# Where the steps of a decay chain stand on VectorE, where the variance square stands on ScalarE, and how early the inverse squares are taken

## The chip, the cores and the metric

One core of one Trainium2 chip. The metric is the device time of the program in microseconds (us); the kernel before took 1195.03 us in the median of 3 runs (1194.54 to 1195.67). PE is TensorE, DVE is VectorE, ACT is ScalarE, POOL is GpSimd, SP is the queue that issues most DMAs.

## The reference

Three stages follow one another on 4 batches of 768 positions, 8 heads of width 48.

```python
# 1: a recurrence over the positions, per head, with complex decays a
scale = np.minimum(mag, 0.999) / (mag + 1e-06)           # mag = |a|
new_re = ar * S_re - ai * S_im;  new_im = ar * S_im + ai * S_re
S_re, S_im = new_re + k[t] (outer) v[t], new_im;  y[t] = q[t] @ S_re
# 2: x = y as 3072 tokens of 384
h = x @ w_in;  e = np.exp(h - max(h));  solu = h * e / (sum(e) + 1e-9)
ln = (solu - mean) / np.sqrt(var + 1e-06) * g_ln;  x = ln @ w_out
# 3: a mixture of 8 experts, the best 2 of noisy logits for each token
out[token] += weight * (np.maximum(x @ w1[e], 0) @ w2[e])
```

All matrices are float32. Each product of stages 2 and 3 is made of three matmuls on parts of float32 (a rounded high part and the rest as a low part).

## The kernel before, in words

The positions are cut into 6 chunks of 128 (c = 0 to 5); a chunk and a batch (b = 0 to 3) make a tile, 24 in all. Every engine has its own program with a function `body(c, b, n)`, called for n = 0 to 28; I call one such call step n. So chunk c is prepared for and used in steps 4c to 4c + 3, and b is n modulo 4. Step n works on four tiles at once, at different depths: tile n (weighing and rotating q and k), tile m = n - 1 (scores, output y), tile i = n - 2 (hidden layer, softmax, LayerNorm) and tile j = n - 3 (second product, gate logits). After step 28 come 62 expert slots (stage 3), which the change does not touch.

The order of the work on each engine is written out by hand; engines wait for each other through semaphores. On DVE a step is: copy the logits `lg`; the low part of z, `zl`; in some steps a `norm` of the decays; the row maximum `nmax` of the hidden layer in `bank`; softmax on `z`; the state; `weigh` (q and k times the inverse `rc`); the products `kp`; the low part of x, `xl`; the products `qp`. PE multiplies `xh` and `xl` with the input weights (the 24 "hidden" matmuls, L1431) in step n after DVE's `xl` of step n - 1. ACT copies `zh`, `kt` and `wide`, copies the scores to `at`, takes exp of `z`, copies `x`, `x2t`, centres `z`, copies `xh`. At the end of the step it squares the centred `z` into `squared` with a sum in `mv` (L892). POOL makes from this sum `rstd` in two small operations (L644, L647), which the copy of `x` needs a step later.

Beside this the decays of later chunks are prepared. DVE builds the running products `cum` of chunk c + 1 during chunk c: `products_start` and then 63 dependent operations (`product_op`: 45 of 128x192 in the chain and 18 of 128x384 in the carries), which `fill` puts between other operations, so that they stand where DVE has to wait for itself. How many are made by the end of each step is a table, `PRODUCTS`. Two chunks ahead ACT takes squares, logs and `scale` of the magnitudes (L708 to L727) in the single buffer `magnitude`; POOL adds between them (`m2` L560 between squares and logs, `zsum` L564 between logs and scale); DVE applies `scale` in `norm` (L1038). When the chain is complete ACT takes its squares (`inverse_squares`, L737 and L738), DVE adds them (`f2`), ACT takes Ln and Exp (`inverse`, L743 and L745) and DVE makes `rc` by a Newton step. At b = 3, behind the loads of q and k (which wait for `qp`), SP issues 18 DMAs that spread `cum`, `md` and `rc` to spare partitions; `weigh` (L1070) of the next step waits for the last of them.

Of the kernel before, what the change touches and what calls it, by code (L numbers as in the profile page):

```python
# [17 lines left out]
C = S // P  # L18
# [69 lines left out]
def solu_moe_program(nc, q, k, v, a_re, a_im, w_in, w_out, g_ln, w_gate, w_noise, noise, w1, w2, out):  # L88
# [3 lines left out]
    with ExitStack() as ctx:  # L92
# [244 lines left out]
        PRODUCTS = ((0, 20, 53, 63), (12, 40, 57, 63))  # L337
# [361 lines left out]
        def _(act):  # L699
# [93 lines left out]
            def body(c, b, n):  # L793
# [8 lines left out]
                if has(j):  # L802
                    act.wait_ge(st_mm, j + 1)
                    wait(act, x2_mm, j)
                    nc.scalar.activation(zh[:].rearrange("p c t -> p (c t)"),
                                         bank[:, 2:4, :].rearrange("p b x -> p (b x)"), ACT.Copy).then_inc(zt_hi, 1)
                if 0 <= m < LIVE:
# [25 lines left out]
                if starting:  # L833
                    neg(2 * c + 2)
                    neg(2 * c + 3)
                if b == 1 and ahead:
                    squares(2 * c + 4)
                if b == 2 and ahead:
                    scale(2 * c + 4)
                if b == 3 and ahead:  # L840
                    logs(2 * c + 5)
                if has(m):
# [32 lines left out]
                if b == 3 and prep:  # L875
                    inverse(2 * c + 2)
# [47 lines left out]
        def _(dve):  # L924
# [221 lines left out]

            def body(c, b, n):
# [3 lines left out]


                share = PRODUCTS[c > 0][b] if prep else 0
                made = [PRODUCTS[c > 0][b - 1] if prep and b else 0]
                first_one = c == 0 and b == 1
                waiting = first_one

                def fill(count=1):

                    for k_ in range(made[0], min(share, made[0] + count)):  # L1160
# [69 lines left out]
                if b == 0 and 0 < c < C - 1:  # L1230
                    products_start(c + 1)
# [15 lines left out]
                if first_one:  # L1247
# [3 lines left out]
                fill(3)  # L1251
                if has(i):
# [4 lines left out]
                    fill()  # L1257
                    dve.wait_ge(solu_step, s0 + 1)
                    V.reciprocal(esum[:, 2:3], esum[:, 1:2]).then_inc(solu_step, 1)
                    fill()  # L1260
# [5 lines left out]
                    fill()  # L1266
# [16 lines left out]
                fill(10)  # L1283
# [7 lines left out]
                fill(share - made[0])  # L1291
# [343 lines left out]
```

## Time and profile before

| | |
|---|---|
| median of 3 runs | 1195.03 us |
| the profiled execution | 1196.79 us, span 1195.0 us |
| mean granted TensorE clock | 0.949 of full |
| PE busy | 1036.7 us (87%) |
| DVE busy | 887.2 us (74%) |
| ACT busy | 618.1 us (52%) |
| POOL busy | 468.4 us (39%) |
| steps 0 to 28 | end at about 630 us |

The span is counted from the first to the last instruction of the profiled execution, all row times from its start. In a timeline row the first number is the start and the second the duration; "[1.21 <-ACT xh L889]" says that the engine had been idle for 1.21 us and what released it. Line numbers are those of the kernel before.

### The profile page before, as it was taken

To read this page: it belongs to the slowest core of one execution; us is meant where nothing else is said; L and a number is where in the kernel's file an instruction comes from. 1 tells how busy PE (TensorE), PEld (TensorE's weight loads), DVE (VectorE), ACT (ScalarE), POOL (GpSimd) and SP (SyncE) were. 2 spreads that over 40 slices of the span, in tenths; PEclk is the share of its full clock that TensorE was granted. 3 is DMA by queue.
4 is the path that set the end of the run, shared out by engine and by line. 5 is a ranking of instruction groups with operands and counts; after the bars stand their busy time and mean duration, and the time that the engine had idled before them with its cause. 6 is when DMAs were issued, how large, how long until landed. Compare 5 with 4: busy or idle time off the path is not lost.

```text
span 1195.0 us, 21893 instructions
## 1 busy us (share of the span) xinstructions
PE 1036.7 (87%) x7866; PEld 979.6 (82%) x7866; DVE 887.2 (74%) x1729; ACT 618.1 (52%) x967; POOL 468.4 (39%) x417
## 2 busy tenths in 40 slices
PE   0036898998898899989947999999999999999996
PEld 0035797897797798878847999999999999999996
DVE  6888989988989989845554776776767777677672
ACT  6354555754754745534533555555555555555551
POOL 4122232443543533344532434434543543453442
PEclk9987899898899899989977999999999999999998
DMA  9420130230130121211406676776667667676640
GB/s 255 154 78 21 44 104 27 58 96 28 55 100 27 47 55 38 58 34 54 126 15 212 215 252 227 247 241 231 248 225 263 248 217 248 216 253 221 218 152 1
DMA packets 85980, 167.51 MB, mean 140 GB/s; under 512 B 18566, under 2 KB 57696, under 8 KB 85872
## 3 DMA queue, kind: packets, MB, share of 16 engines
q1 hardware_dynamic: 72432, 137.71, 35.9%
q0 software_dynamic: 13440, 28.40, 6.5%
q8 instruction: 63, 1.03, 0.4%
q14 instruction: 45, 0.37, 0.1%
HBM read 148.83 MB, written 21.92 MB: 143 GB/s over the span
## 4 chain that ended last, share of the span: by engine, by line
PE 61%; DVE 3%; issue 2%; ACT 1%; DMA 1%; POOL 0%; POOLq 0%; another core or an unknown queue 0%; DVEq 0%; ACTq 0%; SPq 0%
PE bank L1387 22%; PE bank L1567 22%; PE bank L1431 4%; PE bank L1479 4%; PE bank L1378 3%; PE bank L1453 2%; PE bank L1491 1%; PE bank L1497 1%; PE bank L1511 1%; PE bank L1468 0%; DVE zl L1212 0%; DVE w1l L1098 0%; DVE turn L999 0%; DMA xg<-xs,mine 0%; PE bank L1407 0%
## 5 line engine op out<-in xcount | busy, mean ns | idle before, releaser
L911 ACT ACTIVATE hh<-bank 128x256 fp32r<-128x256 f32 x248 | 95.3, 384 | 255.8 <-PE bank L1387 254.8
L1387 PE MATMUL bank<-sxh,w1h 128*128 128x256 f32 x744 | 212.0, 285 | 2.1 <-DVE sxl L1337 2.1
L1387 PE MATMUL bank<-sxh,w1l 128*128 128x256 f32 x744 | 210.3, 283 | 0.0
L1387 PE MATMUL bank<-sxl,w1h 128*128 128x256 f32 x744 | 210.0, 282 | 0.0
L1356 DVE SCALAR_TENSOR_TENSOR hl<-bank,hh 128x256 fp32r<-128x256 f32 x248 | 104.8, 423 | 120.1 <-ACT hh L911 110.0
L681 POOL DMA_INDIRECT out<-yo,mine x62 | 78.0, 1259 | 276.8 <-DVE yo L1349 267.4
L1567 PE MATMUL bank<-w2h,hh 128*128 128x384 f32 x496 | 167.2, 337 | 0.0
L1567 PE MATMUL bank<-w2l,hh 128*128 128x384 f32 x496 | 166.6, 336 | 0.0
L1567 PE MATMUL bank<-w2h,hl 128*128 128x384 f32 x496 | 166.4, 335 | 0.0
L1387 PEld LDWEIGHTS bank<-sxh,w1h 128*128 128x128 f32 x744 | 140.6, 189 | 2.5 <-DVE sxl L1337 2.5
L1387 PEld LDWEIGHTS bank<-sxh,w1l 128*128 128x128 f32 x744 | 141.5, 190 | 0.0
L1387 PEld LDWEIGHTS bank<-sxl,w1h 128*128 128x128 f32 x744 | 141.0, 190 | 0.0
L1104 DVE TENSOR_TENSOR w2l<-raw,w2h 128x768 fp32r<-128x768 f32 x124 | 118.6, 958 | 27.7 <-ACT w2h L755 27.7
L1098 DVE TENSOR_TENSOR w1l<-raw,w1h 128x1024 fp32r<-128x1024 f32 x93 | 113.4, 1222 | 20.2 <-ACT w1h L750 16.7
L1431 PE MATMUL bank<-wi_hi,xh 112*128 112x512 f32 x192 | 84.3, 439 | 28.0 <-issue 24.4
L755 ACT ACTIVATE w2h<-raw 128x768 fp32r<-128x768 f32 x124 | 103.5, 837 | 0.0
L750 ACT ACTIVATE w1h<-raw 128x1024 fp32r<-128x1024 f32 x93 | 97.6, 1052 | 0.0
L620 POOL TENSOR_SCALAR_AFFINE_SELECT at<-at 128x1024 f32<-128x1024 f32 x24 | 27.0, 1126 | 176.4 <-ACT at L845 176.4
L845 ACT ACTIVATE at<-bank 128x1024 f32<-128x1024 f32 x24 | 24.6, 1024 | 138.1 <-PE bank L1453 138.1
L660 POOL DMA_INDIRECT xg<-xs,mine x62 | 86.2, 1390 | 24.5 <-issue 15.6
L1567 PEld LDWEIGHTS bank<-w2h,hh 128*128 128x128 f32 x496 | 94.4, 190 | 0.2 <-DVE hl L1356 0.2
L1567 PEld LDWEIGHTS bank<-w2l,hh 128*128 128x128 f32 x496 | 94.3, 190 | 0.0
(196 smaller groups left out, 2445.7 us busy)
## 6 DMA issues: line engine op xcount, KB each, us to landing
raw<-in_w SPq DMA_DIRECT2D x62, 1536.0 KB
ar<-in_a_re SPq DMA_DIRECT2D x6, 768.0 KB, 4.6
turn<-in_a_im SPq DMA_DIRECT2D x6, 768.0 KB, 6.3
qk<-in_q SPq DMA_DIRECT2D x48, 96.0 KB, 2.3
qk<-in_k SPq DMA_DIRECT2D x48, 96.0 KB, 2.4
out<-wide SPq DMA_DIRECT2D x9, 512.0 KB, 11.8
vt<-in_v SPq DMA_DIRECT2D x24, 192.0 KB, 2.6
xs<-x SPq DMA_DIRECT2D x24, 192.0 KB, 2.7
```

Of the source, the lines that this page charges most:

```text
L660: nc.gpsimd.indirect_dma_start(xg[par][:, u, :], None, xs, bass.IndirectOffsetOnAxis(ap=mine[k][:, u, 0:1], axis=0), bounds_check=NTOK - 1 ...
L681: nc.gpsimd.indirect_dma_start(out, bass.IndirectOffsetOnAxis(ap=mine[k][:, u, 0:1], axis=0), yo[par][:, u, :], None, bounds_check=NTOK - ...
L750: nc.scalar.activation(w1h[par][:, cc, :], raw1[:, cc, :], ACT.Copy).then_inc(w1_hi, 1)
L755: nc.scalar.activation(w2h[par][:, W2C * j:W2C * (j + 1), :], raw2[:, W2C * j:W2C * (j + 1), :], ACT.Copy).then_inc(w2_hi, 1)
L911: nc.scalar.activation(hh[:, f % NH, :], bank[:, f % 2, 0:CAP], ACT.Relu).then_inc(hh_done, 1)
L1098: V.tensor_tensor(w1l[par][:, cc, :], raw1[:, cc, :], w1h[par][:, cc, :].bitcast(F32), ALU.subtract).then_inc(w1_lo, 1)
L1104: V.tensor_tensor(w2l[par][:, cut, :], raw2[:, cut, :], w2h[par][:, cut, :].bitcast(F32), ALU.subtract).then_inc(w2_lo, 1)
L1356: V.scalar_tensor_tensor(out=hl[:, f % NH, :], in0=bank[:, f % 2, 0:CAP], scalar=0.0, in1=hh[:, f % NH, :].bitcast(F32), op0=ALU.max, op1= ...
L1387: ins = MM(dst, stationary[a_](cc), moving[b_](cc), start=(n_ == 0), stop=(n_ == len(terms) - 1))
L1431: ins = MM(bank[:, 4 + half, :], (xh, xl)[a_][0:PR, cc, :], (wi_hi, wi_lo)[b_][0:PR, cc, 512 * half:512 * half + 512], start=(k_ % (3 * NP ...
L1479: ins = MM(bank[:, 0, 0:DM], (zh, zl)[a_][:, cc, :], (wo_hi, wo_lo)[b_][:, cc, :], start=(k_ == 0), stop=(k_ == len(x_terms) - 1))
L1567: ins = MM(bank[:, Y_BANK[par] + u, 0:DM], a_[:, f % NH, rows], b_[par][:, f, :], start=(f == 0 and k_ == 0), stop=(f == FC - 1 and k_ == 2))
```

## The change

Three things are moved. Every operation of before is still there; what changes is where it stands.

1. The table `PRODUCTS` goes. `made` runs on over a chunk, `products_start` stands behind `nmax` in steps with b = 0, and the number of chain operations at each place is fixed. For c > 0, ahead of `nmax` / from `nmax` to the state / ahead of `xl` / at the step's end: before 6 / 6 / 0 / 0 (b = 0), 12 / 7 / 9 / 0 (b = 1), 7 / 7 / 3 / 0 (b = 2), 6 / 0 / 0 / 0 (b = 3); after 0 / 6 / 4 / 0, 16 / 7 / 4 / 0, 10 / 7 / 4 / 0, 5 / 0 / 0 / 0. In chunk 0, before 20 in step 1, 7 ahead of `nmax` of step 2 and 10 ahead of that of step 3; after 7, 22 and 23.
2. On ACT the square of the centred `z` for a tile moves from the end of step n to step n + 1, ahead of the copy of the scores.
3. On ACT the logs of b = 1 and the inverse squares of b = 3 move from behind exp to ahead of the copy of the scores, and the two `inverse` calls one place later each (the end of b = 3, and behind `zh` of the next b = 0).

```diff
@@ ScalarE, body @@
+                if b == 0 and 0 < c < C:
+                    inverse(2 * c + 1)
                 if 0 <= m < LIVE:
                     act.wait_ge(kt_mm, m + 1)
...
+                if has(j):
+                    act.wait_ge(centred, j + 1)
+                    nc.scalar.activation(squared[:], z[:], ACT.Square, accum_out=mv[j % 2][:, 2:3]).then_inc(var_done, 1)
                 if b == 1 and ahead:
                     squares(2 * c + 4)
+                    logs(2 * c + 4)
                 if b == 2 and ahead:
                     scale(2 * c + 4)
                 if b == 3 and ahead:
                     logs(2 * c + 5)
+                if b == 3 and prep:
+                    inverse_squares(2 * c + 2)
+                    inverse_squares(2 * c + 3)
                 if has(m):
                     act.wait_ge(a_mm, m + 1)
...
-                if b == 1 and ahead:
-                    logs(2 * c + 4)
                 if b == 2 and ahead:
                     squares(2 * c + 5)
-                if b == 3 and prep:
-                    inverse_squares(2 * c + 2)
-                    inverse_squares(2 * c + 3)
...
-                if has(i):
-                    act.wait_ge(centred, i + 1)
-                    nc.scalar.activation(squared[:], z[:], ACT.Square, accum_out=mv[i % 2][:, 2:3]).then_inc(var_done, 1)
                 if b == 3 and prep:
-                    inverse(2 * c + 3)
+                    inverse(2 * c + 2)
@@ VectorE, body @@
-        PRODUCTS = ((0, 20, 53, 63), (12, 40, 57, 63))
+                starting = prep and (first_one or b == 0 and c > 0)
+                begun = prep and (b > 0 or c > 0)
+                waiting = not prep or b == 0 or first_one
...
-                if not waiting:
-                    fill(2)
+                if b == 3 and prep:
+                    fill(CHAIN + CARRY)
                 if n <= T:
                     gate()
                 if not waiting:
-                    fill((4, 10, 5, share)[b])
+                    fill((0, 16, 22 if c == 0 else 10, 0)[b])
...
-                fill(10)
+                if begun:
+                    fill(4)
                 if has(m):
                     dve.wait_ge(xt_hi, m + 1)
...
-                fill(share - made[0])
```

Three places in the order of the instructions, in chunk 3. First DVE in step 13 (b = 1), from the products `kp` to the low part `xl`; `ct_98`, `ct_99` are the chain's two temporaries, `cum_73` the running products of chunk 4. Before:

```order
L1093 TENSOR_TENSOR kp<-cum_74,qk 128x8x64 x2
L982 TENSOR_TENSOR ct_99<-cum_73,turn 128x192
L985 TENSOR_TENSOR cum_73<-ct_98,ct_99 128x2x48x2
L977 TENSOR_TENSOR ct_98<-cum_73,ar_69 128x192
L982 TENSOR_TENSOR ct_99<-cum_73,turn 128x192
L985 TENSOR_TENSOR cum_73<-ct_98,ct_99 128x2x48x2
L977 TENSOR_TENSOR ct_98<-cum_73,ar_69 128x192
L982 TENSOR_TENSOR ct_99<-cum_73,turn 128x192
L985 TENSOR_TENSOR cum_73<-ct_98,ct_99 128x2x48x2
L977 TENSOR_TENSOR ct_98<-cum_73,ar_69 128x192
L1287 TENSOR_TENSOR xl<-bank,xh 112x512
```

After:

```order
L1091 TENSOR_TENSOR kp<-cum_74,qk 128x8x64 x2
L975 TENSOR_TENSOR ct_98<-cum_73,ar_69 128x192
L980 TENSOR_TENSOR ct_99<-cum_73,turn 128x192
L983 TENSOR_TENSOR cum_73<-ct_98,ct_99 128x2x48x2
L975 TENSOR_TENSOR ct_98<-cum_73,ar_69 128x192
L1286 TENSOR_TENSOR xl<-bank,xh 112x512
```

Nine chain operations stood between `kp` and `xl`, now there are four.

Then ACT around the start of step 14 (b = 2), from `xh` of step 13 to exp of step 14; the row on `magnitude` is `scale`. Before:

```order
L889 ACTIVATE xh<-bank 112x512
L892 ACTIVATE squared,mv_113<-z 128x1024
L805 ACTIVATE zh<-bank 128x1024
L810 ACTIVATE kt<-bank 128x768
L821 ACTIVATE wide<-state 64x8x48 x2
L727 ACTIVATE magnitude<-magnitude 128x768
L845 ACTIVATE at<-bank 128x1024
L855 ACTIVATE z,esum<-bank,nmax 128x1024
```

After:

```order
L890 ACTIVATE xh<-bank 112x512
L804 ACTIVATE zh<-bank 128x1024
L811 ACTIVATE kt<-bank 128x768
L822 ACTIVATE wide<-state 64x8x48 x2
L839 ACTIVATE squared,mv_113<-z 128x1024
L726 ACTIVATE magnitude<-magnitude 128x768
L853 ACTIVATE at<-bank 128x1024
L863 ACTIVATE z,esum<-bank,nmax 128x1024
```

The square into `squared` stood ahead of `zh`, now it stands behind `wide` and right ahead of `scale`.

Last ACT in step 15 (b = 3), from softplus or the logs on; four rows on `magnitude` are the logs, the rows `ar_69<-cum_73` and `turn<-cum_73` the inverse squares. Before:

```order
L717 ACTIVATE magnitude<-magnitude,tiny 128x768
L719 ACTIVATE magnitude<-magnitude 128x768
L721 ACTIVATE magnitude<-magnitude 128x768
L722 ACTIVATE magnitude<-magnitude,tiny 128x768
L845 ACTIVATE at<-bank 128x1024
L850 ACTIVATE dd<-dd 128x4
L855 ACTIVATE z,esum<-bank,nmax 128x1024
L737 ACTIVATE ar_69<-cum_73 128x6x128
L738 ACTIVATE turn<-cum_73 128x6x128
L737 ACTIVATE ar_69<-cum_73 128x6x128
L738 ACTIVATE turn<-cum_73 128x6x128
```

After:

```order
L839 ACTIVATE squared,mv_112<-z 128x1024
L716 ACTIVATE magnitude<-magnitude,tiny 128x768
L718 ACTIVATE magnitude<-magnitude 128x768
L720 ACTIVATE magnitude<-magnitude 128x768
L721 ACTIVATE magnitude<-magnitude,tiny 128x768
L736 ACTIVATE ar_69<-cum_73 128x6x128
L737 ACTIVATE turn<-cum_73 128x6x128
L736 ACTIVATE ar_69<-cum_73 128x6x128
L737 ACTIVATE turn<-cum_73 128x6x128
L853 ACTIVATE at<-bank 128x1024
L858 ACTIVATE dd<-dd 128x4
L863 ACTIVATE z,esum<-bank,nmax 128x1024
```

The square stands ahead of the logs, and the inverse squares ahead of the copy `at`, where they stood behind exp (`z,esum`).

## Rows read from the trace of the kernel before

**Rows 1.** Busy time by stretches: chunk 3 and chunk 4.
```profile
core 0: us, PE busy (x) PEld busy (x) DVE busy (x) ACT busy (x) POOL busy (x), PEclk, DMA share, GB/s
332.00:423.00 91.00, 83.47 (x700) 74.24 (x699) 82.84 (x190) 53.14 (x79) 39.81 (x36) 0.92 0.22 60
423.00:502.00 79.00, 76.81 (x709) 69.12 (x708) 70.05 (x171) 40.02 (x63) 31.48 (x32) 1.00 0.17 46
```

**Rows 2.** Timeline of DVE, steps 12 to 16: start, duration, idle before.
```profile
344.21 0.69 DVE L1287 TENSOR_TENSOR xl<-bank,xh 112x512 fp32r<-112x512 f32 x1 [1.21 <-ACT xh L889]
...
367.97 0.68 DVE L1287 TENSOR_TENSOR xl<-bank,xh 112x512 fp32r<-112x512 f32 x1
...
370.98 0.95 DVE L1038 TENSOR_TENSOR ar<-ar,magnitude 128x768 f32<-128x768 f32 x1
...
376.12 1.23 DVE L1243 TENSOR_REDUCE nmax<-bank 128x1 f32<-128x1024 f32 x1 [0.44 <-PE bank L1431]
...
390.13 0.16 DVE L1205 COPY lg<-bank 128x16 f32<-128x16 f32 x1
...
400.14 1.21 DVE L1243 TENSOR_REDUCE nmax<-bank 128x1 f32<-128x1024 f32 x1
...
404.00 1.28 DVE L1263 SCALAR_TENSOR_TENSOR z<-z,esum,bank 128x1024 f32<-128x1024 f32 x1 [0.61 <-issue]
...
412.34 1.28 DVE L1084 TENSOR_TENSOR qp<-cum,qk 128x512 f32<-128x512 f32 x2
...
430.89 0.42 DVE L1070 TENSOR_TENSOR qk<-qk,rc 128x256 f32<-128x256 f32 x1 [0.71 <-DMA rc<-rc]
```

**Rows 3.** Timeline of PE, first hidden matmul of step 14.
```profile
368.75 0.47 PE L1431 MATMUL bank<-wi_hi,xh 112*128 112x512 f32 x1 [4.21 <-issue]
```

**Rows 4.** Chain and carry operations by line: ns least/median/most, starts, forms.
```profile
L977 DVE TENSOR_TENSOR ct<-cum,ar x90: 347/359/1879, 24.0 to 458.3; 128x192 f32<-128x192 f32 x90
L999 DVE TENSOR_TENSOR turn<-cum x72: 542/550/2061, 39.8 to 478.1; 128x384 f32<-128x384 f32 x72
```

**Rows 5.** Timeline of ACT, steps 13 to 15.
```profile
362.51 1.06 ACT L892 ACTIVATE squared<-z 128x1024 f32<-128x1024 f32 x1
...
365.28 1.05 ACT L821 ACTIVATE wide<-state 64x384 f32<-64x384 f32 x2
366.81 0.84 ACT L727 ACTIVATE magnitude<-magnitude 128x768 f32<-128x768 f32 x1 [0.47 <-POOL magnitude L564]
...
391.39 0.23 ACT L791 ACTIVATE spl<-spl 128x32 f32<-128x32 f32 x1
392.78 0.94 ACT L717 ACTIVATE magnitude<-magnitude,tiny 128x768 f32<-128x768 f32 x1 [1.16 <-POOL magnitude L560]
...
401.58 1.12 ACT L855 ACTIVATE z<-bank,nmax 128x1024 f32<-128x1024 f32 x1 [3.49 <-DVE nmax L1246]
...
402.68 0.83 ACT L737 ACTIVATE ar<-cum 128x768 f32<-128x768 f32 x1
```

**Rows 6.** POOL's operations by line: ns least/median/most, starts, forms.
```profile
L644 POOL TENSOR_SCALAR rstd<-mv x24: 192/647/2472, 112.2 to 605.4; 128x1 f32<-128x1 f32 x24
L647 POOL TENSOR_TENSOR rstd<-rstd,mhalf x24: 549/588/1292, 112.7 to 605.7; 128x1 f32<-128x1 f32 x24
L564 POOL TENSOR_TENSOR magnitude<-magnitude x8: 1875/1918/2062, 89.6 to 396.4; 128x768 f32<-128x768 f32 x8
```

**Rows 7.** Timeline of DVE and ACT, steps 2, 3 and 19.
```profile
102.64 1.23 DVE L1243 TENSOR_REDUCE nmax<-bank 128x1 f32<-128x1024 f32 x1 [0.45 <-PE bank L1431]
...
133.19 1.11 ACT L855 ACTIVATE z<-bank,nmax 128x1024 f32<-128x1024 f32 x1 [3.83 <-DVE nmax L1246]
...
493.40 0.69 DVE L1287 TENSOR_TENSOR xl<-bank,xh 112x512 fp32r<-112x512 f32 x1 [0.76 <-ACT xh L889]
```

**Rows 8.** The chain that ended last: start, us, what (steps 20 and 21).
```profile
512.48 4.29 issue
516.77 8.53 PE bank L1431 x24
...
536.89 5.68 PE bank L1431 x24
```

More of the change, by code:

```diff
@@ L874, in body @@
                     nc.scalar.activation(x2[par][:], bank[:, 0, 0:DM], ACT.Copy, scale=rstd[par][:, 1:2]).then_inc(x2_evac, 1)
-                if b == 3 and prep:
-                    inverse(2 * c + 2)
                 if has(j):
@@ L1145, in positions @@
                     V.tensor_tensor(gw[:, :, 1], gw[:, :, 0], dd[:, 1, from_:], ALU.mult).then_inc(w_step, 1)
+            made = [0]
             def body(c, b, n):
@@ L1150, in body @@
                 prep = c + 1 < C
-                share = PRODUCTS[c > 0][b] if prep else 0
-                made = [PRODUCTS[c > 0][b - 1] if prep and b else 0]
                 first_one = c == 0 and b == 1
-                waiting = first_one
+                starting = prep and (first_one or b == 0 and c > 0)
+                begun = prep and (b > 0 or c > 0)
+                waiting = not prep or b == 0 or first_one
                 def fill(count=1):
-                    for k_ in range(made[0], min(share, made[0] + count)):
+                    for k_ in range(made[0], min(CHAIN + CARRY, made[0] + count)):
                         product_op(c + 1, k_)
@@ L1229, in body @@
                     norm(2 * c + 3)
-                if b == 0 and 0 < c < C - 1:
-                    products_start(c + 1)
                 if b == 2 and c + 2 < C:
                     norm(2 * c + 4)
-                if not waiting:
-                    fill(2)
+                if b == 3 and prep:
+                    fill(CHAIN + CARRY)
                 if n <= T:
@@ L1246, in body @@
                     V.tensor_scalar(nmax[:, 1:2], nmax[:, 0:1], -1.0, None, ALU.mult).then_inc(max_step, 1)
-                if first_one:
+                if starting:
+                    made[0] = 0
                     products_start(c + 1)
@@ L1250, in body @@
                     state_decays(c + 1)
-                fill(3)
+                if begun:
+                    fill(3)
                 if has(i):
@@ L1256, in body @@
                     V.tensor_scalar(esum[:, 1:2], esum[:, 0:1], 1e-9, None, ALU.add).then_inc(solu_step, 1)
-                    fill()
+                    fill(begun)
                     dve.wait_ge(solu_step, s0 + 1)
                     V.reciprocal(esum[:, 2:3], esum[:, 1:2]).then_inc(solu_step, 1)
-                    fill()
+                    fill(begun)
                     apart(dve, (solu_step, s0 + 2), (rstd_done, 2 * (i - 1)))
@@ L1265, in body @@
                                            op1=ALU.mult, accum_out=mv[par][:, 0:1]).then_inc(solu_step, 1)
-                    fill()
+                    fill(begun)
                     dve.wait_ge(solu_step, s0 + 3)
@@ L1282, in body @@
                     norm(2 * c + 5)
-                fill(10)
+                if begun:
+                    fill(4)
                 if has(m):
```

## The prediction, made before the changed kernel ran

> **What bounds the kernel now.** I read the busy time by stretches first. In the stretch 332 to 423 us, the 91 us of steps 12 to 15 (chunk 3), DVE is busy 82.84 us and PE 83.47; in the 79 us behind it (chunk 4, in which the magnitudes are no longer prepared) DVE falls to 70.05 and PE runs at its full clock [rows 1]. Chunks 0 to 3 are thus set by DVE and by what it waits for, chunk 4 by PE. Everything behind 634 us (the expert slots) is the same code with the same buffers, and I give it no change. So the question is what one chunk of four steps costs.
>
> Then I read DVE's timeline of chunk 3 as a chain of marks. In step 13 the low part of x, `xl`, starts at 367.97, and PE idled 4.21 us for it ahead of the hidden matmuls of step 14 [rows 2, 3]. The norm starts at 370.98, `nmax` at 376.12 (after 0.44 of waiting for PE), `lg` of step 15 at 390.13, `nmax` of step 15 at 400.14, `z` at 404.00, `qp` at 412.34, and the `rc` product of step 16 at 430.89, which waited 0.71 for a DMA [rows 2]. The last interval matters: the SP queue starts its loads and its 18 spreading DMAs only when `qp` is done (412.34 + 1.28), and the `rc` product comes 17.3 us later, with DVE idle at its end. The spread is thus a floor: what DVE saves between those two points is lost, and what delays `qp` of step 15 delays the next chunk one for one.
>
> **The change part by part.** A chain step costs 0.36 us (a carry 0.55), but up to 1.9 or 2.1 where a POOL addition runs beside it [rows 4].
>
> *DVE's chain in step 13.* 16 steps instead of 12 stand ahead of `nmax` (+1.4 us), 4 instead of 9 ahead of `xl` (-1.8 us), and POOL's sum, which now comes later, no longer stretches one of the nine (-1.5 us, the 1.9 of a stretched one less 0.36). On ACT the square, the wait for POOL's addition and the four logs now stand ahead of the copy of the scores. The logs take 3.5 us, the sum before them 1.9 and the square 1.25; ACT had some 4 us idle there, so exp starts about 2.5 us later. Half of that was idle or stretched time on DVE, so I put `kp` of step 13 at +1.0 (ends +0.3 and +2.5). Step 12 adds 4 chain steps ahead of `xl` (1.4 us), of which the 1.21 us that it waited for `xh` [rows 2] is cover: +0.2, contained in that 1.0. `xl` of step 13 then starts at 1.0 - 1.8 - 1.5 = -2.3, and PE's idle time shrinks from 4.21 to about 1.
>
> *The norm of step 14.* It needs `scale` on ACT, which needs POOL's sum. Before, the square was done at 363.6 (1.06 us and the 0.2 for reading its sum out), the sum followed, and scale ran at 366.81 with 0.47 us of waiting [rows 5]. Now the square stands behind the copies of `kt` and `wide`. These end at 366.33 [rows 5], +1.0 is 367.3; square 1.25 gives 368.6; POOL's two small operations 0.65 and 0.59 give 369.8 (the first took 0.19 to 2.47) [rows 6]; the sum 1.92 gives 371.8 [rows 6]; scale 0.84 and two handovers 372.8 [rows 5]. The norm starts 1.8 later than at 370.98 (ends +1.3 and +3.7), while DVE stands ready 2.3 earlier: it idles some 4 us. What was won at `xl` is gone, and PE, done early, waits.
> Behind the norm come 10 chain steps instead of 7: +1.1. `nmax` of step 14 waited 0.44 for PE and no longer does. 1.8 + 1.1 - 0.4 = +2.5, and 0.5 for POOL's select and state products, which now run beside these steps: +3.0. From there to `xl` one more carry stands (+0.55), and 0.8 of waiting and stretching goes: `xl` of step 14 and `lg` right behind it (390.13) at +2.7.
> The Trainium skill (SBUF — State Buffer, "Who interferes with whom") says that a VectorE operation with two SBUF inputs and a GpSimd one that reads SBUF block each other fully. By that rule the 10 steps could lose most of the 4 us that select and state products last, some 2 us a chunk more than I take. The trace bears out the mechanism (a chain step of 1.88 beside an addition) but not always its full size.
>
> *ACT in step 15, the dearest place.* Before, the copy of the scores waited for PE, exp waited 3.49 us for `nmax`, and the inverse squares (four of 0.83 that overlap a little, 3.0 us) [rows 5] ran behind exp. Now, from `lg` at 392.8: softplus ends 1.5 us after it as before [rows 2, 5], 394.3; square 395.6; POOL's two operations 396.9; its addition 398.9; four logs 3.5 us, 402.4; inverse squares 3.0, 405.5; copy of the scores 1.0, 406.5; exp at 406.6 instead of 401.58. The addition could start early before because the square lay a step back; the logs waited 1.16 us for it [rows 5] and will wait about 3. `nmax` is no later than now: DVE has 5 chain steps instead of 6 and the gate behind them. So exp is bound by ACT and 5.0 later, of which the 0.61 us that `z` idles [rows 2] may cover a part: `z` at +4 (ends +1.5, with POOL quick and nothing stretched, and +6). From `z` to `qp` nothing changes, and from `qp` the spread's 17.3 us lead to the next chunk. The newton steps move by some 2 us but have several us of cover in that queue, whose `rc` part is issued last. I take +3.8 for each of chunks 1, 2 and 3: 11.4 us.
>
> *Chunk 0.* ACT's logs ahead of the scores' copy of step 1 hold back the selection, `xh` and `xl`, and 22 chain steps instead of 7 stand ahead of `nmax` of step 2 at 102.64, which now waits for PE [rows 7]. In all there are two more steps ahead of it and some 3.5 us of idle time; in step 3 the inverse squares wait for the end of the chain, which ends just ahead of `nmax`, and put 3.0 + 1.0 us where 1.4 stood ahead of exp at 133.19 [rows 7]. Against that stand fewer stretched steps: +3.6 (ends +1 and +6).
>
> *Chunk 4.* No logs and no sums are left. ACT has some 5 us idle ahead of the copy in step 19, which hides square and inverse squares. `xl` there waited 0.76 for `xh` [rows 7], behind inverses that now come later: -0.8 (ends -2 and +1).
>
> Steps 20 to 28 hold only the moved square, beside PE's matmuls: 0.
>
> *Sum:* 11.4 + 3.6 - 0.8 = +14.2 on the profiled execution's 1196.8, 1211.0. That execution is 1.8 above the median of the runs (1195.0), so the forecast for the median is 1209.
>
> **The rivals.**
> *Faster: the new waits stay covered.* POOL makes four sums of some 1.9 us a chunk [rows 6], and each can stretch a DVE operation by 1.5 [rows 4], 6 us of DVE's 82.84; the change puts more chain steps where POOL is idle. If POOL's two small operations take 0.2 and 0.6 and the chain from square to logs fits behind PE's matmuls, half of that (3 us a chunk) stays won in chunks 0 to 3, 12 us: 1183. It decides where scale starts before 368.7, when DVE becomes ready, and the copy of step 15 before about 402. Against it: my sum of the ACT chain misses both by about 4 us.
> A part of this is the clock. After an idle of 4.29 us the 24 hidden matmuls took 8.53 us at the lower granted level of 1.2 GHz, in the next step 5.68 at 2.4 [rows 8]. Removing 3 us of idle and 2.9 of slow matmuls in step 14 would be worth up to 6 us in each of chunks 0 to 3, if PE set the end there.
> The Trainium skill (TensorE: Matmul & The Clock Gate, Part 1) has the clock fall when the array was idle and rise after sustained work. By that rule the gain is real for PE; it is spent in waiting for DVE all the same.
> *No change: gains and losses cancel.* The shorter wait for `xl` and the fewer stretched operations weigh as much as the delayed exp: 1195.
> *Slower still: PE's clock falls at a new place.* In step 14 PE idles ahead of the x2 transposes and again ahead of the hidden matmuls of step 15. If these then take 2.9 us longer and carry the chain, three chunks add 8 us: 1217.
>
> **How the numbers follow.** The main case has 0.62, the faster rival 0.20, no change 0.08, the still slower one 0.10. A measurement of this kernel tells about 0.2% (2.4 us) from no change. That gives faster 0.20, same 0.08, slower 0.72. With the ends of the terms the main case alone runs from 1199 to 1218. Most of the faster rival and the cases beyond 1219 are left out of the range: 1190 to 1219.
>
> **What would show it.** In the profile after: DVE idle of 3 to 5 us ahead of the norm of steps 6, 10 and 14, released by scale on ACT; ACT's first log in step 15 waiting about 3 us for POOL; exp of step 15 coming directly behind the copy of the scores, with no wait for `nmax`; PE's idle time ahead of the hidden matmuls of step 14 falling from 4.2 to about 1; the distance from the `rc` product of step 12 to that of step 16 growing from 90 to about 94 us; the 17.3 us from `qp` to the `rc` product unchanged. The prediction is wrong if the norm waits less than 1 us, if exp still waits for `nmax` in step 15, or if that distance of 90 us shrinks.

## The result, and the profile after

The changed kernel took 1215.76 us in the median of 4 runs (1214.47 to 1220.54), the kernel before 1194.78 in 4 runs beside it (1193.41 to 1195.67): a ratio of 1.0184 [1.0153, 1.0215], slower by some 21 us. The forecast was 1209, in the range 1190 to 1219. The profiled execution took 1216.96 us, its span is 1215.2, the mean granted clock 0.94 of full.

First the page of the changed kernel, its part on busy time (us, share of the span, instructions):

```profile
PE 1043.0 (86%) x7866; PEld 982.7 (81%) x7866; DVE 876.0 (72%) x1729; ACT 622.9 (51%) x967; POOL 442.7 (36%) x417
```

DVE does the same 1729 instructions in 11 us less than before (887.2), and POOL is busy 26 us less (468.4), while the span is 20 us longer: the same operations are stretched less, and DVE waits 31 us more in all. Then busy time by stretches, from the first `rc` product of chunk 3 to that of chunk 4, and on to that of step 20, of the kernel before:

```profile
340.90:430.90 90.00, 82.47 (x691) 73.64 (x690) 82.28 (x189) 53.14 (x79) 40.11 (x37) 0.92 0.21 60
430.90:513.90 83.00, 79.39 (x725) 71.11 (x723) 67.19 (x163) 44.22 (x70) 32.51 (x35) 1.00 0.17 47
```

and of the changed one (columns as in [rows 1]):

```profile
356.20:452.30 96.10, 84.40 (x667) 73.96 (x667) 78.92 (x189) 52.74 (x78) 34.01 (x37) 0.88 0.20 56
452.30:532.60 80.30, 78.17 (x716) 69.85 (x714) 70.61 (x170) 43.05 (x66) 29.96 (x33) 1.00 0.18 48
```

Chunk 3 lasts 6.1 us longer, and DVE is idle for 17.2 of its 96.1 us where it was for 7.7 of 90.0. Counted in the same way, by the `rc` products at the starts of steps 4, 8, 12, 16 and 20, the changed kernel is late by 4.0, 10.1, 15.3, 21.4 and 18.7 us: chunk 0 cost 4.0, chunks 1 to 3 cost 6.1, 5.3 and 6.0, chunk 4 gave back 2.7, step 20 another 1.3. From step 21 to the end of the tiles the shift stays at 17.4. The other 2.8 us of the span lie in the last tiles' end and the expert slots, which are the same code. The twelve kernels of the experiments have that code too, and their profiles are 0.1 to 3.4 us longer there than the one before, so I count it as spread between executions.

Where the 6.0 us of chunk 3 come from, DVE's timeline shows, to be read against [rows 2]: 

```profile
356.20 0.43 DVE L1068 TENSOR_TENSOR qk<-qk,rc 128x256 f32<-128x256 f32 x1 [3.55 <-DMA rc<-rc]
...
381.39 0.69 DVE L1286 TENSOR_TENSOR xl<-bank,xh 112x512 fp32r<-112x512 f32 x1
...
388.99 0.96 DVE L1036 TENSOR_TENSOR ar<-ar,magnitude 128x768 f32<-128x768 f32 x1 [4.50 <-ACT magnitude L726]
...
391.20 0.36 DVE L983 TENSOR_TENSOR cum<-ct,ct 128x192 f32<-128x192 f32 x1
391.60 1.24 DVE L975 TENSOR_TENSOR ct<-cum,ar 128x192 f32<-128x192 f32 x1
392.76 1.00 DVE L980 TENSOR_TENSOR ct<-cum,turn 128x192 f32<-128x192 f32 x1
393.80 0.89 DVE L983 TENSOR_TENSOR cum<-ct,ct 128x192 f32<-128x192 f32 x1
394.72 1.05 DVE L975 TENSOR_TENSOR ct<-cum,ar 128x192 f32<-128x192 f32 x1
...
397.49 1.22 DVE L1239 TENSOR_REDUCE nmax<-bank 128x1 f32<-128x1024 f32 x1
...
409.99 0.17 DVE L1203 COPY lg<-bank 128x16 f32<-128x16 f32 x1
...
416.94 1.22 DVE L1239 TENSOR_REDUCE nmax<-bank 128x1 f32<-128x1024 f32 x1
...
425.04 0.15 DVE L1254 TENSOR_SCALAR esum<-esum 128x1 f32<-128x1 f32 x1 [5.17 <-ACT z L863]
...
426.00 1.28 DVE L1261 SCALAR_TENSOR_TENSOR z<-z,esum,bank 128x1024 f32<-128x1024 f32 x1 [0.61 <-DVE esum L1257]
...
434.34 1.28 DVE L1082 TENSOR_TENSOR qp<-cum,qk 128x512 f32<-128x512 f32 x2
...
452.26 0.43 DVE L1068 TENSOR_TENSOR qk<-qk,rc 128x256 f32<-128x256 f32 x1 [1.51 <-issue]
```

I cut both timelines at the same marks and subtract:

| chunk 3, us | before | after | difference |
|---|---|---|---|
| `rc` product of step 12 to the norm of step 14 | 30.12 | 32.79 | +2.67 |
| norm to `nmax` of step 14 | 5.14 | 8.50 | +3.36 |
| `nmax` of step 14 to that of step 15 | 24.02 | 19.45 | -4.57 |
| `nmax` to `z` of step 15 | 3.86 | 9.06 | +5.20 |
| `z` of step 15 to the `rc` product of step 16 | 26.89 | 26.26 | -0.63 |

The sum is +6.03. (The third line holds the same 16 chain operations as before, with less waiting and stretching.) DVE waits at two places that it did not wait at before: 4.50 us ahead of the norm, and 5.17 for exp. Between norm and `nmax` nobody waits, but four of the ten chain operations take 0.89 to 1.24 us instead of 0.36 (+2.7), beside POOL. PE's idle time ahead of the hidden matmuls of step 14, 4.21 before [rows 3], is gone there, and PE waits for the copy of x instead (timeline of PE):

```profile
402.46 0.90 PE L1376 MATMUL bank<-ident,x 128*128 128x128 f32 x3 [5.19 <-ACT x L877]
```

ACT's timeline in steps 14 and 15, against [rows 5]:

```profile
384.00 1.06 ACT L839 ACTIVATE squared<-z 128x1024 f32<-128x1024 f32 x1
...
388.12 0.84 ACT L726 ACTIVATE magnitude<-magnitude 128x768 f32<-128x768 f32 x1 [2.97 <-POOL magnitude L563]
390.34 1.03 ACT L853 ACTIVATE at<-bank 128x1024 f32<-128x1024 f32 x1 [1.38 <-PE bank L1451]
...
412.36 1.05 ACT L839 ACTIVATE squared<-z 128x1024 f32<-128x1024 f32 x1
...
416.46 0.94 ACT L716 ACTIVATE magnitude<-magnitude,tiny 128x768 f32<-128x768 f32 x1 [2.97 <-POOL magnitude L559]
...
419.88 0.83 ACT L736 ACTIVATE ar<-cum 128x768 f32<-128x768 f32 x1
...
422.82 1.00 ACT L853 ACTIVATE at<-bank 128x1024 f32<-128x1024 f32 x1
...
423.82 1.10 ACT L863 ACTIVATE z<-bank,nmax 128x1024 f32<-128x1024 f32 x1
```

Both squares are followed by an idle time of 2.97 us, in which POOL makes `rstd` and the sum (timeline of POOL, against [rows 6]):

```profile
385.44 0.19 POOL L643 TENSOR_SCALAR rstd<-mv 128x1 f32<-128x1 f32 x1 [8.38 <-ACT squared L839]
385.71 0.57 POOL L646 TENSOR_TENSOR rstd<-rstd,mhalf 128x1 f32<-128x1 f32 x1
386.27 1.82 POOL L563 TENSOR_TENSOR magnitude<-magnitude 128x768 f32<-128x768 f32 x1
...
391.53 1.09 POOL L619 TENSOR_SCALAR_AFFINE_SELECT at<-at 128x1024 f32<-128x1024 f32 x1 [3.45 <-ACT at L853]
392.60 0.95 POOL L588 TENSOR_TENSOR st<-state,md 128x384 f32<-128x384 f32 x1
393.51 0.96 POOL L590 TENSOR_TENSOR st<-state,md 128x384 f32<-128x384 f32 x1
394.55 1.01 POOL L593 TENSOR_TENSOR state<-st,st 128x384 f32<-128x384 f32 x1
```

POOL was idle for 8.38 us before `rstd`, so the sum did not wait for POOL: it waited for the square, behind which POOL's queue had it. The select and the three state operations are those beside which the four chain operations of 391.60 to 395.77 are stretched: each of the four ends 0.2 us behind one of POOL's (392.84, 393.76, 394.69 and 395.77 behind 392.62, 393.55, 394.47 and 395.56). In step 15 the copy `at` and exp follow the inverse squares without a gap; exp no longer waits for `nmax`.

Last the chain that ended last around step 20, against [rows 8] (start, us, what):

```profile
533.30 2.17 issue
535.47 7.32 PE bank L1429 x24
...
554.35 5.72 PE bank L1429 x24
```

The idle time of PE fell from 4.29 to 2.17 and the 24 hidden matmuls from 8.53 to 7.32 us.

### The profile page after: what moved, and what is told of

The parts are those of the page before. It is cut to its first block, busy times and chain, and to the rows that moved or that the text cites. A ratio compares the mean times of both kernels' runs of the same rounds, so it can differ in the third digit from the quotient of the medians.

```text
span 1215.2 us, 21893 instructions
## 1 busy us (share of the span) xinstructions
PE 1043.0 (86%) x7866; PEld 982.7 (81%) x7866; DVE 876.0 (72%) x1729; ACT 622.9 (51%) x967; POOL 442.7 (36%) x417
## 4 chain that ended last, share of the span: by engine, by line
PE 56%; issue 1%; DVE 1%; DMA 1%; ACT 0%; POOL 0%; POOLq 0%; another core or an unknown queue 0%; DVEq 0%; ACTq 0%; SPq 0%
PE bank L1385 22%; PE bank L1565 21%; PE bank L1429 3%; PE bank L1477 3%; PE bank L1376 3%; PE bank L1451 1%; PE bank L1489 1%; PE bank L1495 1%; PE bank L1509 0%; DVE w1l L1096 0%; DMA xg<-xs,mine 0%; PE bank L1466 0%; DMA tags<-tag,idx 0%; DVE zl L1210 0%; PE bank L1405 0%
## 5 line engine op out<-in xcount | busy, mean ns | idle before, releaser
L1102 DVE TENSOR_TENSOR w2l<-raw,w2h 128x768 fp32r<-128x768 f32 x124 | 118.5, 958 | 27.8 <-ACT w2h L754 27.8
L1376 PE MATMUL bank<-ident,kp 128*128 128x128 f32 x160 | 32.6, 371 | 73.5 <-DVE kp L1091 73.5
L1565 PEld LDWEIGHTS bank<-w2h,hl 128*128 128x128 f32 x496 | 93.4, 188 | 0.0
```

What stands on the lines that cost most here:

```text
L1102: V.tensor_tensor(w2l[par][:, cut, :], raw2[:, cut, :], w2h[par][:, cut, :].bitcast(F32), ALU.subtract).then_inc(w2_lo, 1)
L1376: ins = nc.tensor.transpose(out_, in_, ident[:])
L1565: ins = MM(bank[:, Y_BANK[par] + u, 0:DM], a_[:, f % NH, rows], b_[par][:, f, :], start=(f == 0 and k_ == 0), stop=(f == FC - 1 and k_ == 2))
```

## The experiments

Each was timed in three rounds beside the kernel before (1194.78, 1194.23 and 1195.86 us in the three groups). The indented text ahead of each result is what was expected before the run. A name in brackets is what the run is called below.

### Each part alone on the kernel before

**The chain's new places alone** (chain_alone; all of DVE's part, ACT as before).

```diff
-        PRODUCTS = ((0, 20, 53, 63), (12, 40, 57, 63))
...
-                    fill((4, 10, 5, share)[b])
+                    fill((0, 16, 22 if c == 0 else 10, 0)[b])
...
-                fill(10)
+                if begun:
+                    fill(4)
```

> DVE's part of the change alone (where the 63 chain operations stand, and products_start behind nmax); ACT as before. Theory A (the late square is what costs; the chain's new places cost little without it): the norm of step 14 does not wait for scale, xl of step 13 comes about 2 us earlier, three more steps ahead of nmax of step 14; 1190 to 1197. Theory B (the chain's new places cost by themselves, because ten steps of b = 2 now meet POOL's select and state products, 2.7 us a chunk in the changed kernel): 1200 to 1205, with nmax of step 14 at least 3 us later against the rc product of step 12.

Measured: 1193.03 us (1188.84 to 1196.38), ratio 0.9991 [0.9977, 1.0005]. This lies in the range of theory A, but not by its reason: the norm, which was not to wait, waits 2.2, 2.2 and 1.4 us in steps 6, 10 and 14. The wait is mostly covered: behind the chunk's first `rc` product the norm starts 1.0 us later than before in chunk 1, 0.1 earlier in chunk 2 and 0.7 earlier in chunk 3 (29.38 us, before 30.12).

**The square alone** (square_alone).

```diff
@@ ScalarE, ahead of the copy of the scores @@
+                if has(j):
+                    act.wait_ge(centred, j + 1)
+                    nc.scalar.activation(squared[:], z[:], ACT.Square, accum_out=mv[j % 2][:, 2:3]).then_inc(var_done, 1)
@@ end of the step @@
-                if has(i):
-                    act.wait_ge(centred, i + 1)
-                    nc.scalar.activation(squared[:], z[:], ACT.Square, accum_out=mv[i % 2][:, 2:3]).then_inc(var_done, 1)
```

> The variance square one step on, nothing else. Theory A: POOL's sum comes behind the square, so norm of steps 6, 10 and 14 waits 3 us or more for scale, and the logs of b = 3 wait about 3 us for POOL; exp of b = 3 keeps some of its 3.5 us of cover. About +2 us in each of three chunks: 1199 to 1205. Theory B: the square costs little alone: 1193 to 1197.

Measured: 1190.39 us (1187.33 to 1191.82), ratio 0.9962 [0.9947, 0.9977]: a gain, below both ranges expected. ACT waits for the sum as in the whole change (2.96 us ahead of `scale` in step 14), but the norm is still in time. DVE's timeline of step 14:

```profile
367.06 0.96 DVE L1038 TENSOR_TENSOR ar<-ar,magnitude 128x768 f32<-128x768 f32 x1 [2.27 <-ACT magnitude L727]
...
371.65 1.22 DVE L1243 TENSOR_REDUCE nmax<-bank 128x1 f32<-128x1024 f32 x1
```

The norm is 29.76 us behind the `rc` product of step 12 (337.30), and `nmax` 4.59 behind the norm, with all seven operations in between unstretched and no wait for PE's bank.

**The logs of b = 1 alone** (logs_alone).

```diff
                     squares(2 * c + 4)
+                    logs(2 * c + 4)
...
-                if b == 1 and ahead:
-                    logs(2 * c + 4)
```

> The logs of b = 1 ahead of the scores' copy, nothing else. They take 3.5 us where ACT was idle for 4 us, behind a wait of about 1 us for POOL's addition. Theory A: exp of step 13 at most 1 us later, in three chunks, and in step 1 xh comes about 4 us later; 1194 to 1200. If the logs are what costs in the changed kernel: 1203 or more.

Measured: 1192.0 us (1189.54 to 1193.69), ratio 0.9973 [0.9961, 0.9985], 2 us below the range expected; the norm does not wait.

**The inverse squares and inverse calls alone** (inv_alone).

```diff
+                if b == 0 and 0 < c < C:
+                    inverse(2 * c + 1)
...
+                if b == 3 and prep:
+                    inverse_squares(2 * c + 2)
+                    inverse_squares(2 * c + 3)
...
-                if b == 3 and prep:
-                    inverse_squares(2 * c + 2)
-                    inverse_squares(2 * c + 3)
...
-                    inverse(2 * c + 3)
+                    inverse(2 * c + 2)
```

> The inverse squares ahead of the scores' copy and the two inverse calls one place later, nothing else. Theory A: exp of b = 3 waited 3.5 us for nmax, so 3.0 us ahead of the copy are nearly covered there, and the copy of x comes 3 us earlier, which takes PE's wait of 3 us away; 1192 to 1198. Theory C (the inverse squares by themselves hold up exp in b = 3 and with it qp and the spread): about +3 us in each of chunks 0 to 4, 1205 to 1210.

Measured: 1192.5 us (1187.36 to 1198.18), ratio 0.9977 [0.9956, 0.9998]. In its profile exp of step 15 does not wait for `nmax` any more: the wait of 3.49 us [rows 5] had covered the four squares, and exp starts 1.0 us earlier in chunk 3 than before (59.75 us behind the `rc` product of step 12, before 60.72). `z` is 1.6 us later there all the same, for another reason: POOL's select and state operations now fall beside DVE's small operations between `nmax` and `z`, of which four take 0.78 to 1.09 us, where they took 0.17 to 0.21 before.

None of the four costs anything. Added up, their ratios would make -1.0% (12 us off); together they cost 1.8%. So some 33 us are made by parts meeting each other, and the next runs ask which.

### The whole change with one part put back

**The square back at the step's end** (square_back).

```diff
-                if has(j):
-                    act.wait_ge(centred, j + 1)
-                    nc.scalar.activation(squared[:], z[:], ACT.Square, accum_out=mv[j % 2][:, 2:3]).then_inc(var_done, 1)
...
+                if has(i):
+                    act.wait_ge(centred, i + 1)
+                    nc.scalar.activation(squared[:], z[:], ACT.Square, accum_out=mv[i % 2][:, 2:3]).then_inc(var_done, 1)
```

> The changed kernel with the variance square at the step's end again. The four parts alone came out at 1190 to 1193, so the loss of 21 us is in how they act together. Theory A (the square behind wide and ahead of scale and the logs makes POOL's sums late, and each of the other parts needs these sums earlier): without it the norm waits 2 us instead of 4.5, the logs of b = 3 about 1 us instead of 3, and the loss is gone: 1188 to 1200. Theory D (inverse squares and logs ahead of the copy are too much for ACT whatever the square does): 1206 or more.

Measured: 1196.61 us (1194.43 to 1197.84), ratio 1.0021 [1.0011, 1.0032]. Of the 21 us 19 are gone.

**The logs back behind exp** (logs_back).

```diff
-                    logs(2 * c + 4)
...
+                if b == 1 and ahead:
+                    logs(2 * c + 4)
```

> The changed kernel with the logs of b = 1 behind exp again. They are what ACT does ahead of exp of steps 5, 9 and 13; their move cost at most 2 us a chunk there. Theory A: 1207 to 1213, most of the loss stays, because norm and the logs of b = 3 stay late. Theory D: 1200 to 1206.

Measured: 1214.01 us (1210.99 to 1215.71), ratio 1.0162 [1.0143, 1.0181]. That is 1 us beyond the range of theory A. The medians differ by 2 us from the whole change, and the two intervals overlap. The norm waits longer (5.0 to 5.9 us): the logs now stand behind exp and ahead of the copy of x, and the square of the next step starts later, by 0.7, 0.2 and 1.5 us in chunks 1 to 3, as does the norm. What they cost is in chunk 0: its 4.0 us are gone here (-0.2), while chunks 1 to 3 cost 6.7, 5.3 and 7.1 us.

**The inverse squares and inverse calls back** (inv_back).

```diff
-                if b == 0 and 0 < c < C:
-                    inverse(2 * c + 1)
...
-                    inverse_squares(2 * c + 2)
-                    inverse_squares(2 * c + 3)
...
+                if b == 3 and prep:
+                    inverse_squares(2 * c + 2)
+                    inverse_squares(2 * c + 3)
...
-                    inverse(2 * c + 2)
+                    inverse(2 * c + 3)
```

> The changed kernel with the inverse squares behind exp and the inverse calls in their old places. Exp of step 15 followed the copy of the scores with no wait for nmax, so the 3.0 us of the inverse squares are on the path there. Theory A (this wait and the late square together make the loss of b = 3): exp of b = 3 up to 3 us earlier in chunks 0 to 3, 1201 to 1208. If only the norm of b = 2 costs: 1212 to 1216.

Measured: 1205.23 us (1203.46 to 1206.57), ratio 1.0093 [1.0076, 1.0110]: half of the loss goes. `z` of step 15 stands 65.68 us behind the `rc` product of step 12, in the whole change 69.80, before 63.14.

**The chain back in its old places** (chain_back).

```diff
+        PRODUCTS = ((0, 20, 53, 63), (12, 40, 57, 63))
...
-                    fill((0, 16, 22 if c == 0 else 10, 0)[b])
+                    fill((4, 10, 5, share)[b])
...
-                if begun:
-                    fill(4)
+                fill(10)
```

> The changed kernel's ACT order with DVE's order of before. Theory A: the square makes scale and the logs late here too; 1200 to 1208. Theory B (the chain's places in b = 2, which meet POOL's select and state products, cost 2.7 us a chunk only together with a late norm): 8 to 12 us less than the changed kernel, 1204 to 1208, with nmax of step 14 at most 2 us behind its place against the rc product of step 12.

Measured: 1197.76 us (1195.72 to 1201.10), ratio 1.0040 [1.0026, 1.0054]. As with the square, taking away this one part saves most of the 21 us, here 18. Both ranges expected (from 1200 on) were too high: ACT's late square and its inverse squares together with the logs cost 3.5 us as long as DVE keeps its old places.

### What the pair of chain and square does, and what lies in POOL's queue

**Chain and square together, without logs and inverse squares** (chain_square). The edit is that of the first two experiments in one.

> Only the chain's new places and the late square, logs and inverse squares as before. Each of the two alone was 1190 to 1193, taking either of them away from the changed kernel gave 1197. Theory A (these two are the pair that costs): norm waits 3.5 to 5 us; 1201 to 1207. If it takes the logs or the inverse squares as well: 1192 to 1197.

Measured: 1206.66 us (1205.62 to 1208.04), ratio 1.0095 [1.0074, 1.0116], within what was expected of it. The norm waits 6.2, 3.6 and 3.6 us. The pair makes the half of the loss that is there without the inverse squares. DVE's timeline of step 14 (the `rc` product of step 12 is at 348.80):

```profile
381.04 0.96 DVE L1037 TENSOR_TENSOR ar<-ar,magnitude 128x768 f32<-128x768 f32 x1 [3.63 <-ACT magnitude L726]
...
383.91 0.35 DVE L981 TENSOR_TENSOR ct<-cum,turn 128x192 f32<-128x192 f32 x1
384.30 1.13 DVE L984 TENSOR_TENSOR cum<-ct,ct 128x192 f32<-128x192 f32 x1
385.46 0.89 DVE L976 TENSOR_TENSOR ct<-cum,ar 128x192 f32<-128x192 f32 x1
386.27 1.01 DVE L981 TENSOR_TENSOR ct<-cum,turn 128x192 f32<-128x192 f32 x1
387.32 1.06 DVE L984 TENSOR_TENSOR cum<-ct,ct 128x192 f32<-128x192 f32 x1
388.41 1.03 DVE L998 TENSOR_TENSOR turn<-cum 128x384 f32<-128x384 f32 x2
389.35 1.22 DVE L1240 TENSOR_REDUCE nmax<-bank 128x1 f32<-128x1024 f32 x1
```

Again four of the ten operations are stretched, and `nmax` is 8.31 us behind the norm. Over all kernels of this study this distance in chunk 3 is 4.6 to 5.1 us with the old filling of seven (6.6 once, with the inverse squares alone, 1.9 of it a wait for PE), 5.65 with the ten and either the early square or POOL's sum first, and 8.3 to 8.5 with the ten and the late square (four kernels). What decides is how far POOL's select stands behind the norm: where it starts 2.0 to 3.1 us behind it (all 12 chunks 1 to 3 of those four kernels) the ten take 8.3 to 8.5 us, at 4.8 to 5.0 us (three chunks of chain_alone and square_back) 6.6, at 5.3 to 6.1 us (six chunks) 5.65. Lateness behind the `rc` product alone does not do it: in chunk 3 of pool_first the norm is as late as here (32.20 us, here 32.24), the select stands 5.9 us behind it, and the ten take 5.66. With the late square and POOL's sum behind it ACT takes `scale` late and the copy `at` soon after, so norm and select start close to each other.

**POOL's sum ahead of its two small operations**, in the whole change (pool_first).

```diff
+                if b == 1 and c + 2 < C:
+                    zsum(2 * c + 4)
+                if b == 2 and c + 2 < C:
+                    m2(2 * c + 5)
...
-                if b == 1 and c + 2 < C:
-                    zsum(2 * c + 4)
-                if b == 2 and c + 2 < C:
-                    m2(2 * c + 5)
```

> The changed kernel with POOL's two sums of b = 1 and b = 2 ahead of the two operations on the variance, so that they do not wait for the late square. Theory A (the square costs through POOL's queue): the norm of steps 6, 10 and 14 waits less than 1 us instead of 4.5, the logs of b = 3 do not wait, exp of b = 3 comes 3 us earlier; most of the 21 us goes: 1193 to 1202. Theory D (ACT's order itself, whatever POOL does): 1208 or more.

Measured: 1208.01 us (1206.87 to 1210.42), ratio 1.0116 [1.0092, 1.0139]: 8 of the 21 us go. That is a miss for theory A, by which it was to take away most of the loss, and it stands at the edge of theory D (1208 or more), by which ACT's own order costs. ACT's two waits for POOL are gone; the norm still waits 0.6, 0.6 and 2.4 us, and the ten operations behind it are unstretched (5.66 us). ACT's timeline of step 15:

```profile
404.48 1.04 ACT L839 ACTIVATE squared<-z 128x1024 f32<-128x1024 f32 x1
405.43 0.18 ACT L839 ACTIVATION_READ_ACCUMULATOR squared<-z 128x1 f32 x1
405.52 0.93 ACT L716 ACTIVATE magnitude<-magnitude,tiny 128x768 f32<-128x768 f32 x1
...
411.87 1.00 ACT L853 ACTIVATE at<-bank 128x1024 f32<-128x1024 f32 x1
...
412.87 1.10 ACT L863 ACTIVATE z<-bank,nmax 128x1024 f32<-128x1024 f32 x1
```

No wait is left between square and logs, and still exp stands directly behind `at`: square, four logs, four inverse squares and the copy take 8.4 us and end after `nmax` (409.14 and 1.2 us), and DVE still waits 2.0 us for exp. The waits for POOL were a part of that path, not all of it. Besides, POOL's other sum (1.82 us) now meets a carry operation behind `z` of step 14 (2.22 us instead of 0.55).

**The ten chain operations of b = 2 ahead of the norm instead of behind it**, in the whole change (fill_in_wait).

```diff
+                if b == 2 and prep and c > 0:
+                    fill(10)
...
-                    fill((0, 16, 22 if c == 0 else 10, 0)[b])
+                    fill((0, 16, 22 if c == 0 else 0, 0)[b])
```

> The changed kernel with the ten chain operations of b = 2 ahead of the norm instead of behind it, where DVE idles 4.5 us. They need 4.1 us and then meet neither the wait nor POOL's select and state products. Theory A with the contention term: nmax of step 14 comes 4 to 7 us earlier against the rc product of step 12, in chunks 1 to 3; 1201 to 1206. If only the lateness of POOL's chain (and of ACT behind it in b = 3) counts: 1211 to 1216.

Measured: 1206.54 us (1203.28 to 1208.39), ratio 1.0096 [1.0067, 1.0124], 9 us less than the whole change and half a microsecond beyond the slow end of what was expected. DVE's timeline (`rc` product of step 12 at 347.99):

```profile
377.65 1.88 DVE L983 TENSOR_TENSOR cum<-ct,ct 128x192 f32<-128x192 f32 x1
...
381.57 0.95 DVE L1036 TENSOR_TENSOR ar<-ar,magnitude 128x768 f32<-128x768 f32 x1
382.44 0.55 DVE L1039 SCALAR_TENSOR_TENSOR turn<-turn,magnitude 128x384 f32<-128x384 f32 x1
382.91 0.55 DVE L1041 TENSOR_TENSOR turn<-turn,magnitude 128x384 f32<-128x384 f32 x1
383.38 1.22 DVE L1241 TENSOR_REDUCE nmax<-bank 128x1 f32<-128x1024 f32 x1
```

The norm does not wait, the ten operations lie in the time that it would have waited (one meets POOL's sum, 1.88 us), and `nmax` is 35.4 us behind the `rc` product, as before (35.3), instead of 41.3. The rest of the loss stays: `z` of step 15 is at 64.87, before 63.14, and chunk 0, which this edit does not touch, keeps its 3.7 us.

**The late square with POOL's sum first**, on the kernel before (square_pool): the best two pieces together, with the edits shown above.

> The kernel before with the late square (alone 1190.4) and POOL's sums ahead of the variance operations. It has the shorter way to zh, and no late sum. Theory A: the norm's wait of 2.2 us that the late square alone has goes; 1184 to 1190, faster than both kernels. If the wait was covered: 1190 as with the square alone.

Measured: 1192.63 us (1188.20 to 1195.59), ratio 0.9972 [0.9959, 0.9986]. A miss of 3 us from the slow end: the norm waits 0 to 0.2 us, and yet this is no better than the late square alone (0.9962 [0.9947, 0.9977]), which has the lowest median of all. So the wait of the norm was covered there. `z` of step 15 stands at 63.14 in chunk 3, with the late square alone at 61.95: what was saved at the norm was lost again before `nmax` of step 15 (57.21 against 56.28).

## Why the prediction was right, and which of its sizes were off

*What sets the chunk.* The prediction took the distance from step 15 to the next chunk's `rc` product as a floor set by SP's queue. From `z` of step 15 to the `rc` product of step 16 (and likewise in chunks 1 and 2) it is 26.0 to 27.7 us in all 42 chunks of the 14 kernels, whatever was moved. So a chunk's price is the price at `z` of step 15, as argued. From the end of `qp` it was 16.6 us in the changed kernel, 17.3 before. SP's own timeline shows the floor: before, it issues its 6 loads and stores and the 18 spreading DMAs one right after another from 413.80 to 429.40, and the `rc` product starts 1.5 us later; in the changed kernel from 435.80 to 450.79, and again 1.5.

*PE's wait ahead of step 14.* "From 4.21 to about 1": gone to under 0.9 us at that place, and, as foretold, spent: PE waits 5.19 us for the copy of x.

*The norm of step 14.* +1.8 and DVE idle for some 4 us; measured +2.67 and 4.50. `kp` of step 13 was put at +1.0, the `rc` product ahead of it came at +1.41. Right, a little low.

*Norm to `nmax`: the term that was mis-sized.* It was +1.2 (three more operations +1.1, PE's wait -0.4, and 0.5 for POOL), and measured +3.36 in chunk 3: PE's wait went, the three operations came, and the stretching cost 2.7 us, not 0.5. The Trainium skill (SBUF — State Buffer, "Who interferes with whom") says that a VectorE operation with two inputs in SBUF and a GpSimd one that reads SBUF keep each other out; the prediction put the price by that rule at some 2 us a chunk more than it took. The trace agrees with it (2.7 less 0.5 is 2.2; each stretched operation ends with one of POOL's), and the same ten operations with and without contention are seen in chunk 3 of chain_square (8.31 us) and of chain_alone (5.65). The step that failed is thus the 0.5 us for POOL's operations, against 2.7 measured.

*Exp and `z` of step 15.* The path on ACT was right: from `lg` to exp the prediction added 2.3 us (from +2.7 to +5.0), and it measured +2.4 (`lg` at +4.5, exp at +6.9). The log waited 2.97 us for POOL ("about 3"), the inverse squares stood directly ahead of the copy, exp directly behind it. What was off is what came in from the term above: `z` at +6.66 instead of +4. The sizes +6.1, +5.3 and +6.0 of chunks 1 to 3 stand against 3.8 each, 17.4 against 11.4, and these 6 us are nearly the whole distance of 6.8 between forecast and result; the other terms (+0.4 in chunk 0, -3.2 behind chunk 3, +2.8 behind the tiles) cancel.

*Chunk 0.* +3.6 predicted, +4.0 measured. Here another pair meets: `nmax` of step 2 starts at 107.2 to 107.6 us in the five kernels that have both the chain's new places and the early logs, and at 102.2 to 103.8 in the nine others (102.64 before). *Chunk 4 and steps 20 to 28.* -0.8 and 0 predicted, -2.7 and -1.3 measured. That is not to be credited to the change: between step 16 and step 21 each of the 12 other kernels gains on the profile of before as well, by 1.7 to 7.7 us. PE's long idle in step 20 with the slow matmuls behind it [rows 8] is at least in part a trait of that one execution.

*The rivals.* "Faster, the waits stay covered" had both of its conditions fail (`scale` at 388.12, 31.9 us after the first `rc` product, where it had to be under 27.8; `at` of step 15 at 66.6, where it had to be under 61.1). What it hoped of the clock came and was spent: the 24 hidden matmuls of step 14 are busy 6.04 us instead of 7.33, and PE then waits for x. Yet for each part alone it was the right reading: all four alone are covered, and three of them are faster by their intervals (the inverse squares only just). The prediction priced the parts one after another with shared cover and so got the sign, but it did not say, and I had not seen, that without either the late square or the chain's new places nearly all of the loss would vanish. "Slower still, by the clock": chunk 3 has a clock of 0.88 instead of 0.92, but the hidden matmuls of step 15, which were to take 2.9 us longer, are busy 5.88 us instead of 5.73; PE's busy time in the chunk grew only by 1.9 us, and PE idles for 11.7.

*How the loss builds.* Chain and square: +11 (1206.7), where alone they make -1.8 and -4.4. The inverse squares on top: +10.5 (from 1205.2 to 1215.8), where alone they make -2.3, since the 3.49 us of slack ahead of exp can hide either the later square and sum or the inverse squares, and not both. The distance from `lg` to exp in step 15 shows it, alike within 0.2 us in chunks 1 to 3 of each of these kernels: 11.4 us before, 10.8 with the square alone, 10.4 with the inverse squares alone, 10.9 at most in chain_square and inv_back; but with the late square, POOL's sum behind it and the inverse squares together 13.0 in fill_in_wait, 13.7 in chain_back and logs_back and 13.8 in the whole change. So two pairs add up: chain and square make `lg` of step 15 late (+3.8 in chain_square and +4.5 in the whole change in chunk 3, but -1.3 in chain_back), and square and inverse squares make the way from `lg` to exp longer (+2.3 to +2.4). The logs: +0 to +2. What stays open: in chain_square chunk 1 costs 7.7 us and its norm waits 6.19 us, in chunks 2 and 3 it is 1.6 and 2.9 with 3.6; with logs and inverse squares the chunks are alike. In its trace the lateness is there already in step 6 at ACT's copy `zh`, which waits 2.57 us for PE (0.70 in step 10); no run tells why. Nor was it settled why each part alone gains.

## What to carry to other kernels

Slack is spent once: moves that each fit into the idle time ahead of the same instruction can be free or faster alone (-0.1% to -0.4% here) and cost 1.8% together, so price them jointly at the instruction where their paths meet, and time pairs before the whole. When a wait cannot be avoided, put independent work ahead of the waiting instruction in its queue, not behind it: moving ten operations by one place gave 9 us back. Before a move on one engine, look at what the next engine's queue holds behind the instruction that waits for it; here a sum that needed nothing of the square stood behind it on POOL.

## What the runs showed of the hardware

In these traces a chain operation of DVE that met an operation of POOL lasted until that one had ended. Four chain operations of 0.36 us took 0.89 to 1.24 us beside POOL's select and state operations, each ended 0.2 us behind one of POOL's, and together they lost 2.7 us of the 4.0 that POOL's four took. Beside an addition of 128x768 on POOL, which took 1.80 to 2.06 us in the kernels before and after, a chain operation took 1.84 to 2.02. POOL's smallest operation (`rstd<-mv`, 128x1) took 0.19 us in the median and 0.73 at most in the changed kernel, where before it had a median of 0.65 and took up to 2.47 [rows 6]. The way from the norm over the same ten operations took 5.65 us in chunk 3 of chain_alone and 8.31 in that of chain_square, whose norm starts 2.9 us later behind the `rc` product (6.6 us in three other chunks): such a shift can cost as much in contention as in waiting.

SP's issuing of small DMAs set a floor: 18 of them, of 64, 0.8 and 32 KB, took 12.0 us before and 12.2 after to issue in chunk 3, one after another, 0.62 to 0.74 us each, and the `rc` product that needs the last of them started 1.5 us later.
